# The first stretch of an attention and expert kernel: zeroing, mask, fills, block sums and load order changed

## What was changed

Two of the four value tiles are zeroed by VectorE, without the columns that hold ones; the other two stay with GpSimd. The mask is made in one band and copied. The three fills of the first pair go to banks 7, 4 and 5; the turns that kept TensorE busy between fills are gone. The embeddings are loaded, normalized and turned (in bank 6) in the first step, not behind the second pair. The first block sum was one reduction; now GpSimd and VectorE each sum one half of the block in a tree. Loads are issued in another order.

```diff
-        ps_emb = psum[:, 7, 0:KC * E]
+        ps_emb = psum[:, 6, 0:KC * E]
...
+            sp.dma_start(emb_sb[:, :], emb).then_inc(emb_loaded, 16)
             load_qk(0)
             sp.dma_start(v_blk[:, 0, :], v_blocks[:, 0, :]).then_inc(vb_loaded[0], 16)
-            sp.dma_start(emb_sb[:, :], emb).then_inc(emb_loaded, 16)
-            sp.dma_start(tau_sb[:, 0:1], tau.broadcast_to([P, 1])).then_inc(emb_loaded, 16)
-            load_qk(1)
+            sp.dma_start(tau_sb[:, 0:1], tau.broadcast_to([P, 1])).then_inc(tau_loaded, 16)
             sp.wait_ge(zeros_made, 1)
             load_near(0, 0, free=True)
-            load_qk(2)
+            load_qk(1)
+            sp.wait_ge(zeros_made, 2)
+            load_near(0, 1, free=True)
             sp.wait_ge(mean_made, 1)
...
             load_means(0, 1)
-            load_near(0, 1, free=True)
+            load_qk(2)
             sp.dma_start(v_blk[:, 2, :], v_blocks[:, 2, :]).then_inc(vb_loaded[2], 16)
             load_qk(3)
-            sp.wait_ge(zeros_made, 2)
+            sp.wait_ge(late_zeros_made, 1)
             sp.wait_ge(means_stored[1], 16)
...
+            pool.memset(emb_t[:, :, :], 0.0).then_inc(emb_zeros_made, 1)
             pool.wait_ge(ident_made, 1)
...
                 after(pool.tensor_copy(ident_b[rows, :], ident[rows, rows]))
-            after(pool.memset(mask[:, :, :, :], 0.0))
+            band = mask[:, 0, 1, :]
+            after(pool.memset(band[:, 0:NEAR], 0.0))
             for half in range(2):
-                part = mask[QS * half:QS * half + QS, :, :, 0:NEAR].rearrange("p s t c -> p (s t) c")
+                part = band[QS * half:QS * half + QS, 0:NEAR]
                 after(pool.affine_select(out=part, in_=part, compare_op=ALU.is_ge, fill=NEG, base=0,
-                                         pattern=[[0, 2 * (GT + 1)], [1, NEAR]], channel_multiplier=-1))
+                                         pattern=[[1, NEAR]], channel_multiplier=-1))
                 after(pool.affine_select(out=part, in_=part, compare_op=ALU.is_ge, fill=NEG, base=NEAR - QS,
-                                         pattern=[[0, 2 * (GT + 1)], [-1, NEAR]], channel_multiplier=1))
+                                         pattern=[[-1, NEAR]], channel_multiplier=1))
+            after(pool.memset(band[:, NEAR:SUM0], NEG))
+            after(pool.tensor_copy(mask[:, 0, 0, :], band))
+            after(pool.tensor_copy(mask[:, 0, 2:GT + 1, :], band.unsqueeze(1).broadcast_to([P, GT - 1, SUM0])))
+            after(pool.tensor_copy(mask[:, 1, :, :], band.unsqueeze(1).broadcast_to([P, GT + 1, SUM0])))
             after(pool.memset(mask[:, 0, 0, 0:PAD], NEG))
-            after(pool.memset(mask[:, 1, GT, NEAR - PAD:NEAR], NEG))
-            pool.memset(mask[:, :, :, NEAR:SUM0].rearrange("p s t c -> p (s t) c"), NEG).then_inc(consts_made, 1)
-
-            for i in range(4):
+            pool.memset(mask[:, 1, GT, NEAR - PAD:NEAR], NEG).then_inc(consts_made, 1)
+
+            pool.wait_ge(vb_loaded[0], 16)
+            pool.wait_ge(consts_made, 1)
+            at = BLOCK * D // 2
+            width = at // 2
+            while width >= D:
+                last = pool.tensor_tensor(v_blk[:, 0, at:at + width], v_blk[:, 0, at:at + width],
+                                          v_blk[:, 0, at + width:at + 2 * width], ALU.add)
+                if width > D:
+                    after(last)
+                width //= 2
+            last.then_inc(half_summed, 1)
+            pool.wait_ge(half_summed, 1)
+
+            for i in range(2, 4):
                 pool.memset(v_win[i][:, 0, :, :], 0.0)
...
                 after(pool.memset(v_win[i][SUM0:COLS, :, :, D:D + 1], float(BLOCK)))
-                if i % 2 == 1:
-                    pool.sem_inc(zeros_made, 1)
+            pool.sem_inc(late_zeros_made, 1)
...
-            pool.memset(emb_t[:, :, :], 0.0).then_inc(emb_zeros_made, 1)
             pool.memset(ones[:, :], 1.0)
...
-            def fill(it, par, f, first=False, turned=0):
+            def fill(it, par, f, bank=7, first=False, turned=0):
...
                     pe.wait_ge(q_regrouped, pair + 1)
-                    pe.wait_ge(qk_moved_act, 2 * pair + 1)
-                else:
+                    if not first:
+                        pe.wait_ge(qk_moved_act, 2 * pair + 1)
+                elif not first:
                     pe.wait_ge(qk_moved_dve, pair + 1)
...
                     side = (k_side if what == "k" else q_side)[par]
-                    mm = pe.transpose(ps_qk[:, n * P:(n + 1) * P], side[:, j, :, :].rearrange("p h d -> p (h d)"),
+                    mm = pe.transpose(psum[:, bank, n * P:(n + 1) * P], side[:, j, :, :].rearrange("p h d -> p (h d)"),
                                       ident[:, :])
...
                 n = 2 * (2 * it + par) + g
+                if isinstance(n, int) and n == 0:
+                    pe.wait_ge(emb_moved, 1)
                 if g == 0:
...
             for f in range(3):
-                fill(0, 0, f, first=True)
-                keep_warm(ps_warm, 5)
+                fill(0, 0, f, first=True, bank=(7, 4, 5)[f])
+            pe.wait_ge(emb_normed, 1)
+            for c in range(KC):
+                mm = pe.transpose(ps_emb[:, c * E:(c + 1) * E], emb_n[:, c * P:(c + 1) * P], ident[0:E, 0:E])
+            mm.then_inc(emb_turned, 1)
             pe.wait_ge(key_zeros_made, 1)
...
                 fill(0, 1, f)
-                keep_warm(ps_warm, 3)
             pair_step(0, 0, True, True)
...
-            pe.wait_ge(emb_normed, 1)
-            pe.wait_ge(qk_moved_act, 8)
-            for c in range(KC):
-                mm = pe.transpose(ps_emb[:, c * E:(c + 1) * E], emb_n[:, c * P:(c + 1) * P], ident[0:E, 0:E])
-            mm.then_inc(emb_turned, 1)
             pair_step(1, 0, True, True)
...
         def _(act):
-            def move_k(it, par, first=False):
+            def move_k(it, par, first=False, bank=7):
...
                 act.copy(k_t[par][:, PAD:PAD + S].rearrange("p (c j) -> p j c", j=TILES)[:, 0:4, :],
-                         ps_qk.rearrange("p (j c) -> p j c", c=P)).then_inc(qk_moved_act, 1)
-
-            def move_q(it, par):
+                         psum[:, bank, :].rearrange("p (j c) -> p j c", c=P)).then_inc(qk_moved_act, 1)
+
+            def move_q(it, par, bank=7):
...
                 act.activation(q_t[par][:, :].rearrange("p (c j) -> p j c", j=TILES)[:, 2:6, :],
-                               ps_qk.rearrange("p (j c) -> p j c", c=P), ACT.Copy, scale=SCALE)\
+                               psum[:, bank, :].rearrange("p (j c) -> p j c", c=P), ACT.Copy, scale=SCALE)\
                    .then_inc(qk_moved_act, 1)
...
-            regroup_q(0, 0, first=True)
-            move_k(0, 0, first=True)
-            move_q(0, 0)
-            regroup_q(0, 1, first=True)
-
-            act.wait_ge(emb_loaded, 32)
+            act.wait_ge(ident_made, 1)
+            act.activation(tau_sb[:, 2:3], ident[:, 0:1], ACT.Sqrt)
+            act.wait_ge(emb_loaded, 16)
             act.activation(sq_e[:, :], emb_sb[:, :], ACT.Square, accum_out=nrm_e[:, 0:1])\
...
             act.activation(nrm_e[:, 1:2], nrm_e[:, 0:1], ACT.Sqrt).then_inc(emb_rooted, 1)
-            act.activation(tau_sb[:, 4:5], ident[:, 0:1], ACT.Exp)
+            act.activation(tau_sb[:, 3:4], ident[:, 0:1], ACT.Exp)
+            regroup_q(0, 0, first=True)
+            move_k(0, 0, first=True)
+            move_q(0, 0, bank=5)
+            exps(0, 0, 0, first=True)
+            regroup_q(0, 1, first=True)
             move_k(0, 1, first=True)
-            exps(0, 0, 0, first=True)
             move_q(0, 1)
...
-            def move_kq(it, par, first=False):
+            def move_kq(it, par, first=False, bank=7):
...
                     dve.wait_ge(scored, 2 * pair - 2)
-                src = ps_qk.rearrange("p (j c) -> p j c", c=P)
+                src = psum[:, bank, :].rearrange("p (j c) -> p j c", c=P)
                 dve.tensor_copy(k_t[par][:, PAD:PAD + S].rearrange("p (c j) -> p j c", j=TILES)[:, 4:6, :],
...
                 dve.tensor_scalar(emb_n[:, :], emb_sb[:, :], nrm_e[:, 3:4], None, ALU.mult).then_inc(emb_normed, 1)
-                link(dve.reciprocal(tau_sb[:, 1:2], tau_sb[:, 0:1]))
                 dve.wait_ge(ident_made, 1)
...
-            def block_means(c):
-
-                dve.wait_ge(vb_loaded[c], 16)
-                dve.tensor_reduce(v_mean[:, c, :], v_blk[:, c, :].rearrange("p (t d) -> p d t", d=D),
-                                  AX.X, ALU.add).then_inc(mean_made, 1)
-
+            def invert_tau():
+                dve.wait_ge(tau_loaded, 16)
+                link(dve.reciprocal(tau_sb[:, 1:2], tau_sb[:, 0:1]))
+
+            def sum_blocks():
+
+                dve.wait_ge(vb_loaded[0], 16)
+                width = BLOCK * D // 4
+                while width >= D:
+                    link(dve.tensor_tensor(v_blk[:, 0, 0:width], v_blk[:, 0, 0:width], v_blk[:, 0, width:2 * width],
```

(34 more changed lines are left out.)

## What the kernel has to compute

```python
block, window = (32, 16)
k_sum = k.reshape(B, H, nb, block, D).max(axis=3)
v_sum = v.reshape(B, H, nb, block, D).mean(axis=3)
mask_l = np.abs(pos[:, None] - pos[None, :]) < window
scores_s = scale * np.einsum('bhsd,bhnd->bhsn', q, k_sum) + np.log(block)
scores_all = np.concatenate([np.where(mask_l, scores_l, -1e9), scores_s], axis=-1)
a = softmax(scores_all)
x = np.matmul(a, np.concatenate([v, v_sum], axis=2))
...
logits = xn @ en.T / tau            # rows and expert embeddings normalized
expert_idx = np.argmax(logits, axis=1)
out[mask] = gate_w[mask, None] * (np.maximum(x[mask] @ w1[e], 0.0) @ w2[e])
...
h = np.maximum(x @ w_in, 0.0)
return h * h @ w_out
```

## Where the time went without the edit

| | before |
|---|---|
| median of 3 runs | 585.4 us |
| profiled execution | 588.62 us |
| its span | 586.9 us |
| PE busy | 539.4 us (92%) |
| DVE busy | 282.1 us (48%) |
| ACT busy | 231.7 us (39%) |
| POOL busy | 113.0 us (19%) |

### Its profile

The page is one execution under the profiler, slowest core; times in us unless marked ns, Lnnn a source line. Parts: engine busy times, 40 slices in busy tenths (PEclk is TensorE's granted clock), DMA queues, the critical chain, the costliest instruction groups (busy, mean ns, idle before and its releaser), DMA issues.

```text
span 586.9 us, 11035 instructions
## 1 busy us (share of the span) xinstructions
PE 539.4 (92%) x4482; PEld 486.2 (83%) x4482; DVE 282.1 (48%) x437; ACT 231.7 (39%) x405; POOL 113.0 (19%) x134
## 2 busy tenths in 40 slices
PE   7498779499999896899999999999999999999997
PEld 6377667498989795889988989989989999998995
DVE  4667757556788494745747223232223223223321
ACT  4568656165564343443654222222122222212221
POOL 8282110111107789520100000000000000000000
PEclk9689988579999998999999999999999999999999
DMA  5877860893729694857721002002002002000000
GB/s 181 200 203 180 194 173 30 267 348 120 251 75 323 227 333 158 282 178 254 250 92 54 1 1 73 0 1 71 0 0 71 0 0 71 0 0 37 1 1 36
DMA packets 62655, 69.50 MB, mean 118 GB/s; under 512 B 22512, under 2 KB 47088, under 8 KB 62232
## 3 DMA queue, kind: packets, MB, share of 16 engines
q1 hardware_dynamic: 59160, 57.36, 31.6%
q0 software_dynamic: 3456, 11.60, 5.6%
HBM read 58.88 MB, written 10.06 MB: 117 GB/s over the span
## 4 chain that ended last, share of the span: by engine, by line
PE 68%; DVE 9%; DMA 9%; POOL 8%; issue 4%; SPq 1%; ACT 1%; POOLq 0%; DVEq 0%
PE psum L881 20%; PE psum L882 20%; PE psum L883 20%; POOL win_lo L522 3%; DMA v_blk<-in_v 2%; POOL win_hi L520 2%; DMA k_raw<-in_k 2%; DMA x_rows_sb<-x_rows,idx_g 1%; DMA win_raw<-in_moe_w_in 1%; DMA x_rows_sb<-x_rows,gather_tab 1%; DVE neg_max L1308 1%; PE psum L708 1%; PE psum L666 1%; DVE wb_lo L1561 1%; PE psum L726 1%
## 5 line engine op out<-in xcount | busy, mean ns | idle before, releaser
L883 PE MATMUL psum<-x_hi,win_lo 128*128 128x256 f32 x384 | 108.7, 283 | 0.0
L882 PE MATMUL psum<-x_lo,win_hi 128*128 128x256 f32 x384 | 108.7, 283 | 0.0
L881 PE MATMUL psum<-x_hi,win_hi 128*128 128x256 f32 x384 | 108.5, 282 | 0.0
L1652 DVE TENSOR_TENSOR h_sq<-h_relu 128x512 f32<-128x512 f32 x48 | 33.2, 691 | 126.6 <-ACT h_relu L1248 126.6
L881 PE MATMUL psum<-wb_hi,h_hi 128*128 128x512 f32 x208 | 83.2, 400 | 0.0
L883 PE MATMUL psum<-wb_hi,h_lo 128*128 128x512 f32 x208 | 81.8, 393 | 0.0
L882 PE MATMUL psum<-wb_lo,h_hi 128*128 128x512 f32 x208 | 81.7, 393 | 0.0
L1248 ACT ACTIVATE h_relu<-psum 128x512 f32<-128x512 f32 x48 | 28.7, 597 | 127.4 <-PE psum L883 127.4
L881 PEld LDWEIGHTS psum<-x_hi,win_hi 128*128 128x128 f32 x384 | 73.6, 192 | 1.4
L882 PEld LDWEIGHTS psum<-x_lo,win_hi 128*128 128x128 f32 x384 | 73.6, 192 | 1.4
L883 PEld LDWEIGHTS psum<-x_hi,win_lo 128*128 128x128 f32 x384 | 73.6, 192 | 0.0
(11 more groups left out here) (199 smaller groups left out, 926.0 us busy)
## 6 DMA issues: line engine op xcount, KB each, us to landing
w_raw<-in_moe_w SPq DMA_DIRECT2D x56, 512.0 KB, 6.1
win_raw<-in_moe_w_in POOLq DMA_DIRECT2D x8, 512.0 KB, 5.2
w_raw<-in_moe_w_out SPq DMA_DIRECT2D x8, 512.0 KB, 5.1
k_raw<-in_k SPq DMA_DIRECT2D x8, 384.0 KB, 3.6
q_raw<-in_q SPq DMA_DIRECT2D x8, 384.0 KB, 5.5
v_blk<-in_v SPq DMA_DIRECT2D x3, 1024.0 KB, 8.0
v_win<-in_v SPq DMA_DIRECT2D x16, 192.0 KB, 3.9
x_rows<-x_all SPq DMA_DIRECT2D x8, 384.0 KB, 4.7
```

The source lines that it names most:

```text
L881: pe.matmul(o, l_hi, r_hi, start=start, stop=False)
L882: pe.matmul(o, l_hi, r_lo, start=False, stop=False)
L883: return pe.matmul(o, l_lo, r_hi, start=False, stop=stop)
L1652: dve.tensor_tensor(h_sq[c % 2][:, :], h_relu[c % 2][:, :], h_relu[c % 2][:, :], ALU.mult)\
```

## On the chip

Faster: a run takes 0.58% less time than it did.

Over 20 runs each, the changed kernel took 584.39 us in the median (580.56 to 586.04) and the kernel before 587.03 us (583.68 to 592.13). The ratio is 0.9942 with a 95% interval of 0.9918 to 0.9966: 0.58% faster, or 3.4 us of 587.03. It is not the quotient of the two medians, which differ by 2.6 us. A second set of 12 runs gave 583.36 us and 0.9951 (0.9923 to 0.9979). The forecast had been 5.9 us, from 585.4 to 579.5; the 585.4 us were the median of only 3 runs, and 20 runs put the same kernel at 587.03.

What follows compares the result with a forecast made beforehand. Up to about 50 us the order of loads and their releases was taken as the bound, not an engine. Terms of 4.2 + 2 = about 6 us off the chain led from 585.4 to 579.5 us, range 574.5 to 585.5.

Steps and rivals of the forecast that it cites:

- the earlier zeroing of two value tiles: VectorE clears two tiles before its first keys arrive; near loads start about 10 us earlier and fill the idle 4.5 us.
- The step that failed: Chain from first block sum to the store of the second block's sums: 4.2 + 2 = about 6 us less.
- the keys as a reason against: Third pair's loads go behind the means, so a fill ahead of the first values may wait for them; no size given.
- The two terms: Means made at 14 us, not 18.2 (4.2 us), and second block load down from 10.22 to about 8 us (2 us).
- earlier scores: Ahead of the first means: scores come about 1.5 us earlier, part of putting the means at 14 us, not 18.2.
- the trees: First block sum: GpSimd and VectorE each sum half a block tile, below 3.1 us in place of the 3.60 us.
- The second block load: Load of the second megabyte of block rows: meets less traffic, 10.22 down to about 8 us.
- The clock: TensorE loses its warming turns; a fall of its granted clock sooner would cost a microsecond or so.
- all work behind 60 us is the same and simply begins earlier: Everything after 60 us: unchanged work that only starts earlier; no size of its own.

## Looking back

### Why the gain came, and why it was about half of the forecast

In what follows a scaled output is the result of one half of a pair of heads in the attention stage, 16 in all; its start is read in one profile of each kernel.

**The main cause of the gain is the earlier zeroing of two value tiles.** Before, GpSimd zeroed them behind the mask, so the near loads were issued from 13.33 us and the DMA engines stood at a share of 0.10 from 10 to 15 us. VectorE zeroes them in its first 5 us, the near loads leave from 3.21 us, and the share becomes 1.05. That zeroing alone, put into the kernel before, gave a ratio of 0.9952 (0.9905 to 0.9999) against 0.9942 (0.9918 to 0.9966) for the whole change; without it the rest of the change gave 0.9982 (0.9954 to 1.001). The zeroing alone also brought GpSimd's sum of the second block from 28.91 to 23.89 us, 5.0 of the 6.3 us of the whole change. This step of the prediction held. How the gain travels from there to the end is not shown: with the zeroing alone the lead was 2.0 us at output 1, 0.4 us at output 8 and 3.8 us at output 16.

**The step that failed is the sum: about 6 us taken off one chain was booked as 6 us off the end.** The chain was block sum, second block load, GpSimd's sum of it and its store, for which SyncE waits before it issues the third pair's near loads. It did get shorter by that much: GpSimd starts the second block at 22.66 us and not 28.91, 6.3 us earlier. But those near loads left only 3.8 us earlier, at 34.58 us and not 38.41. They wait for a second thing, the first pair's second values, which free their tile. In the kernel before, these had ended at about 36.0 us, so the block chain was 2.4 us longer than the one behind it; and they themselves came only 1.5 us earlier. The two make the 3.8 us but for a tenth.

The values came so little earlier because they hang on another wait. TensorE's order puts a fill with the third pair's keys ahead of the first values, and these keys were now issued at 21.48 us behind the near loads and the means (17.05 before) and regrouped from 26.48 us, not 23.24: 3.2 us later. Before, the first values had waited for the means, until 29.36 us; now they wait for that fill, until 28.23 us. So the first scaled output, which does not need the second block at all, began at 29.43 us for 31.21, 1.8 us earlier, the eighth 2.9 us earlier, and the time fell by 3.4 us by the ratio (2.6 us by the medians). The prediction named the keys as a reason against, but gave them no price.

**The two terms.** The means were to be made 4.2 us earlier; they were made 3.35 us earlier (14.86 for 18.21), yet stored only 1.3 us earlier (16.93 for 18.23), since SyncE was still issuing near loads. The 4.2 us had not been added up: the prediction gave 1.5 us for earlier scores and about 0.5 us for the trees (3.60 against below 3.1). In the trace VectorE begins its sum 3.0 us earlier (11.56 for 14.54), in part because one of two score maxima (0.9 us) now stands behind the sum, and the rest, 0.35 us, is the shorter sum. The trees had no measurable part in the gain: with one reduction in their place the ratio was 0.9949. A cost of this order was left out of the forecast: VectorE regroups the second pair's keys behind the sum, at 15.60 us and not 10.83, and TensorE's next fill waited 5.6 us for that. The second block load was to fall from 10.22 to 8 us; it took about 5.2 us (17.37 to 22.6). So the load lost 5.0 us where 2 had been forecast and the store of the means 1.3 where 4.2 had been; that they add up to 6.3 us, close to the forecast 6, is luck.

**Why a better order did not bring the rest.** From 10 to 30 us the DMA engines are at a share of 1.00 to 1.06 in the changed kernel. Three things share them: the near rows and means, the keys and queries of later pairs, and the megabytes of block rows whose sums the third and later pairs need. What is moved ahead delays another, and the fixed orders of SyncE and GpSimd pass the delay on. With the second pair's keys first and its near loads late, output 1 came 2.2 us earlier and output 3 was 1.1 us later, behind fourth keys that took 7.61 us to land. With the second block moved back, output 3 came 2.3 us earlier and output 5 was 4.9 us later. With the fourth keys ahead of the third block, output 3 came 1.7 us earlier and output 5 3.9 us later. A second profile of the changed kernel lay 0.6, 1.3 and 1.6 us ahead of the first at outputs 1, 3 and 5, so the shifts at output 3 are near that spread; those at output 5, and the chains of waits behind them, are not. Three simpler reorderings left the time of the changed kernel as it was (0.9941, 0.9933, 0.9963), and these two, with the second block moved back and with the fourth keys ahead, had no gain left that is clear of noise (0.9984, 0.9979). The second pair's keys first and its near loads late, together, gave 0.9894 (0.9845 to 0.9944) in 6 runs; whether that is better than the change stays open. What is shown is that these waits take turns; that the engines' capacity alone is the limit is not shown, for leaving out 0.47 MB of near loads did not bring output 1 or 3 earlier, though that kernel took 581.21 us in 4 runs.

The same share of busy DMA engines can move very different amounts: at shares of 1.00 and 1.01 the engines moved 186 GB/s from 15 to 20 us and 375 GB/s from 25 to 30 us, where a large block passes. The near rows come in runs of 256 bytes (64 values of 4 bytes). The Trainium skill, page "DMA: Bandwidth & Descriptors", section "Specifications", says that transfers want at least 512 bytes for full rate; the two stretches agree in direction, though they do not separate packet size from direction and mix.

**The clock.** The prediction feared a microsecond or so for the missing warming turns. The granted clock did fall, to 0.54 and 0.50 between 15 and 25 us (0.50 is the 1.2 GHz level; the kernel before had 0.62 and 0.69), after TensorE had stood idle for 5.6 us. The four turns of the second pair's first fill took 1.11 us, against 0.66 us in the kernel before at a clock of 1.00; those of its third fill took 1.11 us in both. Putting the turns back did not change this (1.09 and 1.11 us) and gave 0.9978 (0.9941 to 1.0014); nothing was won.

**Not separated.** The prediction held that all work behind 60 us is the same and simply begins earlier. It is the same, but it does not take the same time: from output 8 to output 16 the kernels took 45.3 to 48.9 us (before 48.7, changed 47.6 and 47.0). This goes with the clock around 70 us. In the kernel before, with the warming turns put back, and with the second pair's keys first it was 0.50 to 0.58 from 70 to 75 us, and the stretch took 48.7 to 48.9 us. In three others (the zeroing alone, keys first with near loads late, and the second pair's near loads left out) it was 1.00, and the stretch took 45.3 us. Four turns near 71 us took 1.11 us in the kernel before and 0.66 us with the zeroing alone. The stretch from 70 to 75 us, the kernel before and then the zeroing alone (us, busy PE, PEld, DVE, ACT, POOL; granted clock, DMA share, GB/s):

```profile
70.00:75.00 5.00, 3.58 (x33) 3.13 (x34) 2.12 (x4) 1.61 (x3) 0.10 (x1) 0.58 0.76 126
```

```profile
70.00:75.00 5.00, 3.64 (x86) 3.16 (x90) 3.16 (x7) 2.71 (x7) 1.36 (x1) 1.00 0.81 146
```

That difference is as large as the whole gain. About 1.1 of the 4.0 us by which the changed kernel leads at output 16 arose there, and 3.4 of the 3.8 us with the zeroing alone; no run shows whether the change causes it or whether it varies from one execution to the next. The mask, the three banks and the embeddings were not tried alone; together with all else but the zeroing they are inside 0.9982.

### What to carry to other kernels

When a chain of waits is to lose 6 us, look in the trace of before for the place where it meets the next chain, and read when that one was ready. Here it was the issue of the third pair's near loads: the block chain stood there only 2.4 us behind the values of the first pair, so more than that could be booked only as far as those values came earlier too. A transfer issued early is not free: in a full stretch it takes its time from the transfers behind it, and a queue that issues in order passes it on. Before preferring one order of loads by its first mark, follow the later ones: two orders were about 2 us ahead at the third output (of one profile of the changed kernel) and 4 to 5 us behind at the fifth, and their time was no better than before the change within the noise.

### What the runs showed of the hardware that was not expected

- Issuing a DMA can itself take long: the same near load (L354), whose issue takes 0.64 us where the engines have room, took 3.25 us in the changed kernel (7.09 to 10.34 us) and 4.42 us once in the kernel before (24.29 to 28.71 us), while the DMA share was 0.88 to 1.05. The Trainium skill, page "Perfetto Trace Analysis", section "DMA Instruction — HWDGE (DVE, Sync)", says that a DMA engine can start on the descriptors before all of them are generated, because the descriptor buffer fills up; the long issues agree with such a limit, but no run here isolates it.
- A row of granted clock can disagree with the durations beside it. With the one reduction it read 1.00 from 15 to 25 us, while four turns took 1.12 us, as long as in the changed kernel at 0.54 and 0.50. Where the clock carries an argument, check it against the duration of a known group.
- The same instructions from output 8 to output 16 took 45.3 us where the clock stayed at 1.00 around 70 us and 48.7 to 48.9 us where it fell to between 0.50 and 0.58.
- The part behind the attention stage, the same in both kernels, took 476.7 and 473.7 us in two profiles of one kernel. A single span can't carry a verdict on 3 us.
